# Routing gates carried in the token rows, fewer indirect transfers a tile, and the last stage's rows loaded in parts

### What does this kernel compute?

```python
# attention -> x: 3072 tokens x 384
skip_score = x @ w_skip
do_compute = skip_score > 0
xc = x[do_compute]
logits = xc @ w_gate                       # 8 experts
e_idx = np.argmax(logits, axis=1)
probs = np.exp(logits - logits.max(-1, keepdims=True))
probs /= probs.sum(-1, keepdims=True) + 1e-09
gate_w = probs[np.arange(len(xc)), e_idx]
for e in range(E):
    mask = e_idx == e
    h = np.maximum(xc[mask] @ w1[e], 0.0)          # 384 x 1024
    y[mask] = gate_w[mask, None] * (h @ w2[e])     # 1024 x 384
out[do_compute] = xc + y
# dense block on all tokens
h = out @ w_in                              # 384 x 2048
g = h * np.clip(h + 3.0, 0.0, 6.0) / 6.0
return g @ w_out                            # 2048 x 384
```

### Which lines change?

- `xa` gets a 385th column. After the routing ScalarE stores all 3072 gates into it with one transfer of single elements, behind a semaphore `col_out`.
- The tile loop gathers 385 columns at once; its two gate gathers are gone. The first tile still gathers its rows (now from `xb`) and its gates apart; the second tile waits for the column.
- In a turn of the GpSimd loop the index columns are copied first. Each half of the scatter waits for its own half of the result.
- The last stage's group of 512 rows is loaded by four transfers, each with a semaphore, and the transposes run part by part. The wait for the last gathers moves behind the first group's load.
- TensorE runs 32 matmuls of the identity before the first group's transposes.

```diff
-            sp.wait_ge(xg_in, tiles * (16 * SB) + 2 * 16 * SB)
-            sp.sem_inc(sp_turns, 1)
-            sp.wait_ge(gate_in, tiles * (16 * SB) + 2 * 16 * SB)
-            sp.sem_inc(sp_turns, 1)
+            sp.wait_ge(gate_in, 16 * SB)
 
             def load_group(g):
                 free(sp, tp_done, g * KD + (KD - 1), KD)
-                sp.dma_start(x_in, xb[bass.ds(g * GT, GT), :].rearrange("(a p) n -> p a n", p=P)).then_inc(xin_s, 16)
+                for i in range(GT // P):
+                    sp.dma_start(x_in[:, i, :], xb[bass.ds(g * GT + i * P, P), :]).then_inc(xin_s[i], 16)
...
             load_group(0)
+            sp.wait_ge(xg_in, tiles * (16 * SB) + 2 * 16 * SB)
+            sp.sem_inc(sp_turns, 1)
...
-            def gather(at):
+            def gather(at, rows=xa, cols=DM + 1):
                 for i in range(SB):
-                    pool.indirect_dma_start(out=xg[:, i, 0:DM], out_offset=None, in_=xa[:, :],
+                    pool.indirect_dma_start(out=xg[:, i, 0:cols], out_offset=None, in_=rows[:, :],
                                             in_offset=bass.IndirectOffsetOnAxis(ap=at[i], axis=0)).then_inc(xg_in, 16)
...
-            gather(first)
+            gather(first, xb, DM)
             pool.wait_ge(gate_out, 16)
-            pool.wait_ge(gate_zero, 16)
             gather_gates(first)
+            pool.wait_ge(col_out, 16)
             ready(pool, keep_done, 0)
             ready(pool, gx_done, 0)
             gather(second)
-            gather_gates(second)
             pool.wait_ge(tables, 1)
             with pool.Fori(0, tiles) as t:
 
+                pool.wait_ge(sc_out, t * (16 * SB) + 16)
+                pool.sem_inc(turns, 1)
+                columns(to_col, t)
+                columns(from_col, t + 2)
                 ready(pool, keep_done, t + 1)
                 pool.sem_inc(turns, 1)
                 ready(pool, gx_done, t + 1)
                 pool.sem_inc(turns, 1)
-                columns(from_col, t + 2)
-                pool.wait_ge(cols_done, t * (2 * SB) + SB)
+                pool.wait_ge(cols_done, t * (2 * SB) + 2 * SB)
                 pool.sem_inc(turns, 1)
                 gather([x[:] for x in from_col])
-                gather_gates([x[:] for x in from_col])
-                pool.wait_ge(sc_out, t * (16 * SB) + 16)
-                pool.sem_inc(turns, 1)
-                columns(to_col, t)
-                pool.wait_ge(cols_done, t * (2 * SB) + 2 * SB)
-                pool.sem_inc(turns, 1)
-                ready(pool, yg_done, t * SB + (SB - 1))
-                pool.sem_inc(turns, 1)
                 for i in range(SB):
+                    ready(pool, yg_done, t * SB + i)
+                    pool.sem_inc(turns, 1)
                     pool.indirect_dma_start(out=xb[:, :], out_offset=bass.IndirectOffsetOnAxis(ap=to_col[i][:], axis=0),
...
             act.dma_start(gate_by_token[0:N, :].rearrange("(i p) o -> i (p o)", p=P), gate_T[0:UNITS, :]).then_inc(gate_out, 16)
+            for s in range(RAW):
+                act.wait_ge(x_out[s], 32 * UNITS // RAW + 32)
+            act.dma_start(xa[0:N, DM:DM + 1].rearrange("(i p) o -> p i o", p=P), gate.rearrange("p (i o) -> p i o", o=1),
+                          allow_slow_non_contiguous=True).then_inc(col_out, 16)
...
                 act.wait_ge(xg_in, t * (16 * SB) + 2 * 16 * SB)
-                act.wait_ge(gate_in, t * (16 * SB) + 2 * 16 * SB)
                 keep(t + 1)
...
             def transpose_group(g):
-                pe.wait_ge(xin_s, g * 16 + 16)
                 free(pe, g6_done, g * K2, 1)
-                for k in range(KD):
-                    for i in range(GT // P):
+                for i in range(GT // P):
+                    pe.wait_ge(xin_s[i], g * 16 + 16)
+                    for k in range(KD):
                         ins = pe.transpose(TP[k][:, i * P:(i + 1) * P], x_in[:, i, k * P:(k + 1) * P], ident[:])
-                    ins.then_inc(tp_done, 1)
+                        if i == GT // P - 1:
+                            ins.then_inc(tp_done, 1)
...
+            for i in range(32):
+                pe.matmul(TP[0][:, 0:P], ident[:], ident[:], start=True, stop=True)
             transpose_group(0)
...
-    xa = nc.dram_tensor("xa_dram", (N + 1, DM), F32, kind="Internal").ap()
+    xa = nc.dram_tensor("xa_dram", (N + 1, DM + 1), F32, kind="Internal").ap()
```

More of the change, by code:

```diff
@@ L111, in build @@
         three = sb("three", [P, 1])
-        zrow = sb("zrow", [1, DM])
+        zrow = sb("zrow", [1, DM + 1])
         logits = sb("logits", [P, UNITS, GW])
@@ L276, in build @@
         gate_out = sem("gate_out")
+        col_out = sem("col_out")
         gate_in = sem("gate_in")
@@ L310, in build @@
         wml_done = sem("wml_done")
-        xin_s = sem("xin_s")
+        xin_s = [sem(f"xin_s{i}") for i in range(GT // P)]
         tp_done = sem("tp_done")
@@ L451, in _ @@
             pool.dma_start(xa[N:N + 1, :], zrow[:]).then_inc(sc_out, 16)
+            pool.dma_start(xb[N:N + 1, :], zrow[:, 0:DM]).then_inc(gate_zero, 16)
             pool.dma_start(gate_by_token[N:N + 1, :], zrow[:, 0:1]).then_inc(gate_zero, 16)
@@ L512, in _ @@
             pool.wait_ge(sc_out, 16)
+            pool.wait_ge(gate_zero, 32)
             pool.wait_ge(tables0, 1)
             first, second = ([idx_first[:, x + i:x + i + 1] for i in range(SB)] for x in (0, SB))
-            gather(first)
+            gather(first, xb, DM)
             pool.wait_ge(gate_out, 16)
-            pool.wait_ge(gate_zero, 16)
             gather_gates(first)
+            pool.wait_ge(col_out, 16)
             ready(pool, keep_done, 0)
@@ L839, in step @@
                 for x in (xa, xb):
-                    act.dma_start(x[bass.ds(n * P, P), :], y_sb[s]).then_inc(x_out[s], 16)
+                    act.dma_start(x[bass.ds(n * P, P), 0:DM], y_sb[s]).then_inc(x_out[s], 16)
             copy_k(0, 0)
@@ L1179 @@
     out = nc.dram_tensor("out_dram", (DM, N), F32, kind="ExternalOutput").ap()
-    xa = nc.dram_tensor("xa_dram", (N + 1, DM), F32, kind="Internal").ap()
+    xa = nc.dram_tensor("xa_dram", (N + 1, DM + 1), F32, kind="Internal").ap()
     gate_by_token = nc.dram_tensor("gate_dram", (N + 1, 1), F32, kind="Internal").ap()
-    xb = nc.dram_tensor("xb_dram", (N, DM), F32, kind="Internal").ap()
+    xb = nc.dram_tensor("xb_dram", (N + 1, DM), F32, kind="Internal").ap()
     build(nc, out=out, xa=xa, xb=xb, gate_by_token=gate_by_token, **args)
```

### Where does the old version spend its time?

How to read it: one execution, slowest core, us unless ns; L and a number is a source line. 1 busy time by engine, 2 the same in 40 slices (tenths; PEclk the granted TensorE clock), 3 DMA queues, 4 the chain that set the end, 5 groups by cost and what they waited for, 6 DMA issues and landing times.

```text
span 751.7 us, 13784 instructions
## 1 busy us (share of the span) xinstructions
PE 697.5 (93%) x4981; PEld 602.0 (80%) x4981; DVE 416.1 (55%) x593; ACT 287.4 (38%) x523; POOL 143.5 (19%) x185
## 2 busy tenths in 40 slices
PE   1899898977999999956999999999999999999997
PEld 1777777867999999955888888888888888888885
DVE  5899999975567666654654433433343343334332
ACT  0234243412555555533554333433243333334332
POOL 8344444203344444440000000000000000000000
PEclk9999999986899999987999999999999999999999
DMA  8788887126466555633430200200020010001001
GB/s 336 261 287 305 304 293 278 65 85 248 136 226 240 222 211 205 216 100 127 112 120 1 84 0 0 84 0 0 0 84 0 0 53 31 0 0 43 0 1 42
DMA packets 27789, 90.10 MB, mean 120 GB/s; under 512 B 4306, under 2 KB 13582, under 8 KB 22516
## 3 DMA queue, kind: packets, MB, share of 16 engines
q1 hardware_dynamic: 17232, 74.03, 27.7%
q10 hardware_dynamic: 7524, 9.47, 3.6%
q0 software_dynamic: 3008, 6.28, 2.5%
HBM read 73.26 MB, written 17.32 MB: 120 GB/s over the span
## 4 chain that ended last, share of the span: by engine, by line
PE 80%; DVE 9%; issue 4%; DMA 2%; POOL 2%; ACT 1%; ACTq 1%; POOLq 0%; DVEq 0%; SPq 0%
PE psum L1059 23%; PE psum L1061 23%; PE psum L1060 23%; PE psum L1001 3%; DVE attention L570 2%; DVE attention L589 2%; DVE attention L606 1%; PE psum L1096 1%; DVE attention L597 1%; DMA attention<-wg_in_dram 1%; PE psum L1039 1%; PE psum L950 1%; PE psum L960 1%; PE psum L1033 1%; PE psum L1055 1%
## 5 line engine op out<-in xcount | busy, mean ns | idle before, releaser
L775 DVE SCALAR_TENSOR_TENSOR last<-last,psum 128x512 f32<-128x512 f32 x96 | 66.0, 688 | 156.3 <-ACT last L903 156.3
L903 ACT ACTIVATE last<-psum,three 128x512 f32<-128x512 f32 x96 | 66.2, 689 | 153.9 <-PE psum L1061 153.9
L1059 PE MATMUL psum<-xT_hi,wm_hi 128*128 128x512 f32 x288 | 112.4, 390 | 1.6 <-DVE xT_lo L760 1.6
L1059 PE MATMUL psum<-g_hi,wm_hi 128*128 128x512 f32 x288 | 112.5, 391 | 0.0
L1061 PE MATMUL psum<-g_hi,wm_lo 128*128 128x512 f32 x288 | 112.2, 389 | 0.0
L1060 PE MATMUL psum<-xT_lo,wm_hi 128*128 128x512 f32 x288 | 112.1, 389 | 0.0
L1061 PE MATMUL psum<-xT_hi,wm_lo 128*128 128x512 f32 x288 | 112.1, 389 | 0.0
L1060 PE MATMUL psum<-g_lo,wm_hi 128*128 128x512 f32 x288 | 112.0, 389 | 0.0
L779 DVE TENSOR_TENSOR g_lo<-last,g_hi 128x512 fp32r<-128x512 f32 x96 | 66.5, 693 | 67.3 <-ACT g_hi L906 67.3
L906 ACT CAST g_hi<-last 128x512 fp32r<-128x512 f32 x96 | 59.7, 622 | 74.7 <-DVE last L775 74.7
L1059 PEld LDWEIGHTS psum<-xT_hi,wm_hi 128*128 128x128 f32 x288 | 54.0, 188 | 14.0 <-issue 2.9
(11 more groups left out here) (135 smaller groups left out, 1123.8 us busy)
## 6 DMA issues: line engine op xcount, KB each, us to landing
experts<-w_in_dram SPq DMA_DIRECT2D x17, 1536.0 KB, 6.6
attention<-wrkv_dram SPq DMA_DIRECT2D x24, 1024.0 KB, 5.0
attention<-wrkv_dram SPq DMA_DIRECT2D x24, 260.0 KB, 2.8
last<-wm_in_dram SPq DMA_DIRECT2D x16, 384.0 KB, 3.3
xa_dram<-attention ACTq DMA_DIRECT2D x24, 192.0 KB, 2.3
xb_dram<-attention ACTq DMA_DIRECT2D x24, 192.0 KB, 2.4
last<-xb_dram SPq DMA_DIRECT2D x6, 768.0 KB, 5.4
out_dram<-last SPq DMA_DIRECT2D x6, 768.0 KB, 3.8
```

Of the source, the lines that this page charges most:

```text
L775: nc.vector.scalar_tensor_tensor(out=g6[i], in0=rel[i], scalar=6.0, in1=FP[i], op0=ALU.min, op1=ALU.mult).then_inc(g6_done, 1)
L903: nc.scalar.activation(rel[i], FP[i], ACT.Relu, bias=three[:, 0:1]).then_inc(rel_done, 1)
L1059: pe.matmul(dst, a_hi, b_hi, start=first, stop=False)
```

### What were the times without the change?

| what | value |
|---|---|
| time, median of 3 (lowest to highest) | 754.79 us (754.45 to 755.16) |
| the profiled execution's own time | 753.47 us |
| its span in the profile | 751.7 us |
| TensorE matmul busy | 697.5 us (93%) |
| GpSimd busy | 143.5 us (19%) |
| last expert tile's final matmul ends | about 330.05 us |
| first transpose of the last stage starts | 343.13 us |
| granted TensorE clock, 198 to 330 us | 1.00 |
| granted TensorE clock, 330 to 343 us | 0.59 |
| granted TensorE clock, 343 to 347 us | 0.64 |
| twelve transposes at a group change (411.02 us) | 1.31 us |

### What was expected?

TensorE was taken to bound the expert tiles, leaving gains only at the boundary before the last stage: -4.5 us there, +2.5 at group changes, +0.5 for the column store, net -1.5 us: 753.3 us, range 749.0 to 757.8.

### Faster or slower?

New time over old: 1.0024, so close to no change.

| what | before | after |
|---|---|---|
| time, median of 20 | 754.76 us (753.15 to 756.38) | 756.83 us (753.91 to 758.47) |
| the profiled execution's own time | 753.47 us | 756.96 us |
| its span | 751.7 us | 755.2 us |
| GpSimd busy | 143.5 us | 124.6 us |

The ratio after to before is 1.0024, with a 95% interval of 1.0016 to 1.0033: the change made the kernel slower by about 1.8 us (1.2 to 2.5). The two profiled executions lie 3.5 us apart; that of before was 1.3 us faster than the median of its kernel, so the traces show the places of the difference better than its whole size.

The account below looks back on a forecast made before the run.

Parts of the forecast that it names:

- +0.5 for the column store: At the start: storing the gate column as 3072 single elements may hold up the weight load or second gather; 0.5 us allowed.
- That the expert tiles would not gain from fewer transfers: In the expert tile loop: TensorE has no idle there, so fewer GpSimd transfers per tile gain nothing.
- 3 us for the scatter without gate gathers and by halves: Between last expert tile and last stage: the second scatter leaves near 333.0 instead of 336.02 us, saving 3 us.
- "About 2 us" for the load in four parts, less 0.5: Same boundary: only three transposes follow the last part, saving about 2 us; splits starting after all transposes cost about 0.5 back.
- That the idle matmuls hold the clock: Before the last stage: identity matmuls should keep the clock up for the transposes, within the load's saving of about 2 us.
- 0.4 to 0.6 us at each of five group changes: In the last stage: first transposed block ready 0.65 us later, slack at most 0.25 us; 2.5 us lost in all.
- The column store as the way to slower: Store takes over 15 us, ScalarE's first weight split starts late, first expert tile slips about 5 us: 758 us; slower 0.26.

### Why was the prediction wrong?

The prediction was 753.3 us, 1.5 us faster, with a range of 749.0 to 757.8; the measured 756.83 us is inside the range, but slower, not faster. The main cause of the slower time is the load in four parts with its transposes part by part. It cost 3.2 us at the five group changes and 1.9 us through the clock under the first products of the last stage, more than the 2.3 us that the change won at the boundary in the profile. The prediction counted -3 us for the scatter, -1.5 for the load in parts, +2.5 for the group changes and +0.5 for the column store; the traces show -2.2 (up to the issue of the load), about -0.1, +3.2 and nothing for these, and +1.9 for the clock, which the sum did not have. With the load and the order of the transposes put back and everything else of the change kept, the kernel took 752.13 us, 0.9961 of before (0.9944 to 0.9977).

- **That the expert tiles would not gain from fewer transfers: borne out.** They took 143.45 us before and 143.58 after, though GpSimd's busy time fell from 143.5 to 124.6 us. TensorE sets their pace.
- **3 us for the scatter without gate gathers and by halves: right in kind, too high.** From the last expert product to the second scatter's issue it was 6.31 us before (336.02 - 329.71) and 3.97 us after (334.44 - 330.47): 2.34 us. Each half first waits for VectorE's result, and the two scatters are still issued one behind the other, at 332.79 and 334.44. Part of it is lost again at the landing: the last scatter took 2.21 us to land before, 2.53 in the changed kernel and 2.77 to 3.57 in four variants of it with the same scatter, so that the load could leave 2.2 us earlier here and 1.2 to 2.0 us earlier there. Why the scatters land later was not tested.
- **"About 2 us" for the load in four parts, less 0.5: wrong.** From the first load to the first product it was 8.97 us before and 8.85 us after. The prediction took the last of the four parts to land no later than the whole. It left 1.32 us after the first and took 4.37 us of its own, so the four landed 5.69 us after the first issue, against 4.51 us for one transfer. These 1.18 us ate the 1.30 us that were saved from the last landing to the first product (343.08 to 347.54 before, 342.81 to 345.97 after). In a second execution of the same code, with only the later groups changed, the stretch from first load to first product took 8.28 us, so the parts saved 0.1 to 0.7 us, less than half of the 1.5 forecast. The Trainium skill (DMA: Bandwidth & Descriptors, Anatomy of one DMA) gives every transfer issued by GpSimd a fixed part of about 2.0 us beside its bytes. These loads are issued by SyncE, and there the trace shows the like: a quarter of the rows took 2.4 to 4.4 us from issue to landing, not a quarter of 4.5.
- **That the idle matmuls hold the clock: half right, and the missing half cost 1.9 us.** They held it at 1.00 through the transposes. The sum stopped there. From 338 to 343 us TensorE was busy for only 1.63 of the five microseconds; the clock fell from 2.4 to 1.2 GHz near 343 us, TensorE then waited 2.52 us for the splits, and the first nine products ran 0.43 us apart. With identity matmuls run up to the first product the clock stayed at 1.00, the last stage became 1.87 us shorter, and the ratio to before went from 1.0024 to 1.0001 (0.9991 to 1.0011). Before the change the clock was back at 1.00 behind the slow transposes, ahead of the first product; the sum counted their 2.84 us as pure loss. The Trainium skill (TensorE: Matmul & The Clock Gate, Loop structure matters more than you think) warns of this pattern, a wait for a transfer followed by matmuls at the low clock. The trace agrees: behind waits of 1.67, 0.93 and 0.82 us for the parts and 2.52 us for the splits the products ran at half speed. With the rows in one load again the 32 identity matmuls did not even bridge the wait for it: TensorE stood still for 4.13 us ahead of the transposes, and they took 2.82 us at the low clock, as before the change.
- **0.4 to 0.6 us at each of five group changes: the mechanism was right, the size too low.** It was 0.63 us each. Three splits follow each other on ScalarE and VectorE, and the next group's first product waits for the last of them. Transposed block by block, the first split starts after four of twelve transposes and the chain is done just as TensorE needs it (414.01 against 414.26 us); part by part it starts after ten. The prediction took the 0.25 us between the two as slack; but 0.23 us of it pass between the end of a split and the product that waits for it (345.74 to 345.97 us in the first group), so hardly any of the delay of 0.65 us was absorbed. With the old order put back from the second group on, and nothing else, the last stage was 3.34 us shorter and the kernel 753.98 us, 0.9987 of before (0.9974 to 0.9999).
- **The column store as the way to slower: did not happen.** ScalarE issued it in 1.01 us. It took 13.3 us to land, not far from the 15 us that the prediction feared, but the gather that needed it started some 9 us later still, and TensorE had no wait in the expert tiles but the 1.8 us at their start that it had before.

With both losses mended at once (old order from the second group on, identity matmuls up to the first product, and one store of zeros moved) the kernel took 751.82 us, 0.9952 of before (0.9936 to 0.9968): 5.4 us off the changed kernel, close to the sum of the two single mendings, 2.8 + 1.7 = 4.5 us, given intervals of about 1 us each. In the traces the last stage became 4.95 us shorter, 3.34 and 1.87 us by the single mendings. The two causes do not overlap.

Left open: from the stages of the traces the changed kernel should lose 2.7 us (5.07 - 2.33), and the medians say 1.8 (1.2 to 2.5). The execution of before that was profiled was 1.3 us faster than its median, and which of its stages was the lucky one cannot be seen from one trace. The column and the shorter list of gathers were not run by themselves.

### What carries over to other kernels?

When a load is cut into parts to hide it once, look at every other place where the same routine runs: here the order that suited the one exposed load delayed the first result at five places where the data had long been there. A stage's gain is summed up to the first full-speed product, not to the end of the wait: time saved in front of a matmul stage is given back if TensorE arrives there at the low clock, and slow little matmuls just ahead may be what brings the clock up. Cutting a transfer pays only as far as the work it hides exceeds the delay of its last piece; read the issue times and the landing of the last piece before counting the overlap.

### What did the runs show that I had not expected?

- Twelve transposes at half clock (2.82 us, with the first product 4.42 us after their start) beat three bursts at full clock: the products behind the slow ones ran 0.23 us apart, those behind the fast ones 0.43 us.
- Two stretches that the change scarcely touches differ between the six profiled executions, one of each kernel, by almost as much as the effect: the first expert product started between 185.87 and 187.27 us, and the expert tiles took 142.10 to 143.58 us. In the latter the granted clock came back near 189 us in the shortest and near 193 us in the longest, after the same wait. Comparing stage by stage, from a common product on, removed this: the last stage of three kernels agreed within 0.12 us.
- Storing 3072 single elements (12 KB) from ScalarE took 1.01 us to issue and 13.3 us to land, and delayed nothing on the path: its first reader came some 9 us after the landing.
